# Three low halves of an attention prologue moved from VectorE to GpSimd

## The edit

VectorE made three low halves in single instructions: that of head 0's second query half (64x384) and those of heads 1 and 2 (128x768). GpSimd makes them now. It has the scaling and the subtraction as two instructions, the scaled columns go through a buffer (`scaled`, in the storage of `pt_second[0]`), and each low half is made in two column halves of 384. Head 0's and head 1's come ahead of the first `normalise`; the two column halves of head 2 stand behind the `normalise` of tiles 2 and 3. SyncE's queue has a wait more ahead of its load of raw queries and keys.

```diff
+            sp.wait_ge(first_q_lo, 1)
             sp.wait_ge(first_dots, 4)
             load_raw(2, 0)
...
             pool.wait_ge(first_lo, 2)
+            scaled = pt_second[0][:, 0:2, :].rearrange("p a n -> p (a n)")
+            def lower(to, src, hi, rows, cols, scale, count):
+                nc.gpsimd.tensor_scalar(scaled[rows, cols], src, scale, 1.0, ALU.mult, ALU.mult).then_inc(scaled_made, 1)
+                pool.wait_ge(scaled_made, count)
+                return nc.gpsimd.tensor_tensor(to, scaled[rows, cols], hi, ALU.subtract)
+            def split_lo(h, half, count):
+                c, cols = h % SETS, first_halves[half]
+                pool.wait_ge(hi_made, h + 1)
+                last = lower(q_cross[c][:, cols], raw[h // 2 % 2][h % 2][:, cols], q_main[c][:, cols].bitcast(F32),
+                             slice(0, P), cols, scale_col[:, 0:1], count)
+                if half == 1:
+                    last.then_inc(lo_made, 1)
+            cols = first_halves[1]
+            lower(q_cross[0][0:D, cols], raw[0][0][0:D, cols], q_main[0][0:D, cols].bitcast(F32),
+                  slice(0, D), cols, -SCALE, 1).then_inc(lo_made, 1)
+            pool.wait_ge(lo_made, 1)
+            split_lo(1, 0, 2)
+            split_lo(1, 1, 3)
+            pool.wait_ge(lo_made, 2)
...
                 normalise(n, j)
+                if n in (2, 3):
+                    split_lo(2, n - 2, n + 2)
...
-                    .then_inc((first_q_lo, lo_made)[half], 1)
+                    .then_inc(first_q_lo, 1)
...
                 clamp(n, n)
-                if n == 0:
-                    split_lo(1)
...
-                if n == 4:
-                    split_lo(2)
...
             first_queries(0)
-            first_query_lo(1)
             first_queries(1)
```

More of the change, by code:

```diff
@@ L167, in bucket_attention_and_two_mlps @@
         first_q_lo = sem("first_q_lo")
+        scaled_made = sem("scaled_made")
         act_setup = sem("act_setup")
```

## What the kernel has to compute

```python
q_bits = (np.einsum('bhsd,dk->bhsk', q, proj) > 0)
k_bits = (np.einsum('bhsd,dk->bhsk', k, proj) > 0)
mask = q_bucket[:, :, :, None] == k_bucket[:, :, None, :]
scores = np.where(mask, scale * np.matmul(q, k.transpose(0, 1, 3, 2)), -1000000000.0)
attn = softmax(scores)
x = matmul(attn, v)                  # to 1536 x 512
h = x @ w_in; g = P(h) / Q(h); x = g @ w_out
h2 = x @ w_in2; g2 = h2 * clip(h2 + 3, 0, 6) / 6
out = g2 @ w_out2
```

## The kernel as it stood

| What | Before |
|---|---|
| median of three runs | 748.52 us (747.99 to 750.46) |
| the profiled execution: its time, its span | 748.35 us, 746.6 us |
| TensorE busy | 739.5 us, 99% |
| VectorE busy | 477.8 us, 64% |
| ScalarE busy | 435.7 us, 58% |
| GpSimd busy | 171.8 us, 23% |
| TensorE busy from 0 to 9, 9 to 20, 20 to 40 us | 7.53, 9.73, 19.58 us |

### Profiler output for the unedited kernel

How to read it: one execution, slowest core, us unless ns; L and a number is a source line. 1 busy time by engine, 2 the same in 40 slices (tenths; PEclk the granted TensorE clock), 3 DMA queues, 4 the chain that set the end, 5 groups by cost and what they waited for, 6 DMA issues and landing times.

```text
span 746.6 us, 10926 instructions
## 1 busy us (share of the span) xinstructions
PE 739.5 (99%) x3724; PEld 584.4 (78%) x3724; DVE 477.8 (64%) x897; ACT 435.7 (58%) x785; POOL 171.8 (23%) x176
## 2 busy tenths in 40 slices
PE   9999999999999999999999999999999999999997
PEld 4676777767667888888888888888888888888886
DVE  7987887878678888898889898732223222242223
ACT  5877787778678887776668888732212122221211
POOL 3444454555414452000000444510000000000000
PEclk9999999999999999999999999999999999999999
DMA  7465644553102332000000323300001000010001
GB/s 191 110 162 134 161 121 122 131 125 81 35 1 73 97 97 73 1 0 0 0 0 0 113 86 108 91 28 0 1 1 56 0 0 0 0 57 0 1 1 57
DMA packets 35002, 43.22 MB, mean 58 GB/s; under 512 B 4160, under 2 KB 23312, under 8 KB 34960
## 3 DMA queue, kind: packets, MB, share of 16 engines
q1 hardware_dynamic: 34640, 42.15, 20.9%
q10 hardware_dynamic: 320, 0.53, 0.3%
HBM read 26.61 MB, written 3.15 MB: 40 GB/s over the span
## 4 chain that ended last, share of the span: by engine, by line
PE 96%; DVE 2%; DMA 1%; ACT 0%; POOL 0%; issue 0%; SPq 0%; DVEq 0%; POOLq 0%
PE y_ps L1026 35%; PE h_ps L949 12%; PE h_ps L951 12%; PE h_ps L950 12%; PE t_ps L911 9%; PE o_ps L929 8%; PE s_ps L901 4%; PE s_ps L897 4%; PE p_ps L873 1%; DMA raw<-in_q 1%; PE p_ps L929 1%; DVE probs L665 1%; POOL k_cross L405 0%; ACT probs L453 0%; DVE pt_first L680 0%
## 5 line engine op out<-in xcount | busy, mean ns | idle before, releaser
L778 DVE SCALAR_TENSOR_TENSOR t_abs<-t_abs,h_ps 128x512 f32<-128x512 f32 x48 | 33.0, 688 | 187.3 <-ACT t_abs L535 187.3
L949 PE MATMUL h_ps<-x_hi,slot 128*128 (+1 forms) x384 | 149.8, 390 | 0.0
L950 PE MATMUL h_ps<-x_lo,slot 128*128 (+1 forms) x384 | 149.4, 389 | 0.0
L951 PE MATMUL h_ps<-x_hi,slot 128*128 (+1 forms) x384 | 149.4, 389 | 0.0
L535 ACT ACTIVATE t_abs<-h_ps,three_col 128x512 f32<-128x512 f32 x48 | 33.1, 689 | 192.1 <-PE h_ps L951 192.1
L419 POOL TENSOR_TENSOR slot<-w_raw,slot 128x512 fp32r<-128x512 f32 x64 | 81.7, 1294 | 206.7 <-ACT slot L479 206.7
L1026 PE MATMUL y_ps<-g_hi,slot 128*128 128x512 f32 x384 | 126.1, 389 | 0.0
L1026 PE MATMUL y_ps<-slot,g_hi 128*128 128x512 f32 x384 | 118.2, 389 | 0.0
L412 POOL TENSOR_SCALAR probs<-probs,row_inv 128x768 f32<-128x768 f32 x96 | 86.6, 907 | 107.4 <-DVE row_inv L670 107.4
L453 ACT ACTIVATE probs<-probs,least 128x768 f32<-128x768 f32 x96 | 89.9, 937 | 18.1 <-DVE probs L665 17.4
L665 DVE TENSOR_SCALAR_CACHE_REDUCE probs<-s_ps 128x768 f32<-128x768 f32 x96 | 91.6, 955 | 3.5 <-PE s_ps L901 1.7
(11 more groups left out here) (85 smaller groups left out, 1101.4 us busy)
## 6 DMA issues: line engine op xcount, KB each, us to landing
w_raw<-in_moe_w_in SPq DMA_DIRECT2D x32, 256.0 KB, 2.6
w_raw<-in_moe_w_out SPq DMA_DIRECT2D x32, 256.0 KB, 2.7
raw<-in_q SPq DMA_DIRECT2D x16, 192.0 KB, 3.1
v_nat<-in_v SPq DMA_DIRECT2D x16, 192.0 KB, 3.2
raw<-in_k SPq DMA_DIRECT2D x15, 192.0 KB, 3.3
k_main<-q_main SPq DMA_DIRECT2D x15, 192.0 KB, 2.6
k_cross<-q_main SPq DMA_DIRECT2D x15, 192.0 KB, 3.0
k_cross<-q_cross SPq DMA_DIRECT2D x15, 192.0 KB, 3.5
```

Source lines behind the costliest of these rows:

```text
L949: mm(h_ps[b][:, :], w_hi, x_hi[:, kt, cols], start=(kt == 0), stop=False)
L950: mm(h_ps[b][:, :], w_hi, x_lo[:, kt, cols], start=False, stop=False)
L951: last = mm(h_ps[b][:, :], w_lo, x_hi[:, kt, cols], start=False, stop=(kt == KT - 1))
```

## On the chip

The edit hardly moved the run time (+0.27%).

The changed kernel took 750.87 us (median of 17 runs, 749.37 to 754.15) against 748.56 us before (17 runs, 747.99 to 750.73). The ratio is 1.0027 with a 95% interval of 1.0016 to 1.0038: about 0.3% slower. The profiled execution took 749.37 us with a span of 747.6 us; before, 748.35 us and 746.6 us. So it is the quickest of the 17, and its trace shows 1.0 of the 2.3 us. One run of the kernel before, beside the experiments, took 1256.72 us at a mean TensorE clock of 0.575 and is left out of every comparison as a slow run.

A forecast was written before the change was run, and what follows sets the result against it. TensorE's unbroken run, started by head 1's low keys, was taken to set the end. Tile 6 1.6 us later, less 0.40 us and about as much again, was put at net about 0.9 us: 749.4 us, range 748.2 to 751.2.

The forecast's parts named there:

- The transfer of head 1's low keys moves from 12.64 to about 14.25 us: SyncE queue: GpSimd makes head 1's low half in two serial pairs of about 1.65 us, so the store goes out later.
- The pairs of scaling and subtraction: GpSimd, per column half of 384: subtraction 1.12 us, scaling an estimated 0.5 us, about 1.65 us a pair.
- Head 1's first tile (tile 6) moves by 1.6 us, to 21.6 us: TensorE's start of head 1, waiting for its low keys, moves from 19.99 to about 21.6 us.
- the 7.35 us between that transfer's issue and TensorE's start: From issue of head 1's low-key store at 12.64 us to tile 6 at 19.99 us, in the kernel before.
- Tiles 0 to 5 were to come earlier: Start of the kernel: three instructions leave VectorE, the larger two 1.02 and 1.54 us, so these tiles come earlier.
- Some of it comes back, net 0.9 us: TensorE's 0.40 us wait for VectorE at 23.31 us goes, with about as much slower pace; net about 0.9 us later.
- Head 2's low half still lands before it is needed: Made on GpSimd between the normalisations, head 2's low half was to be in time; no delay was priced.
- The two engines stretching each other, pairs of 2.2 us, priced at 751.3 us: GpSimd and VectorE slow each other, tile 6 another 1.7 us back, near 751.3 us; slower outcome given 0.13.

## Looking back

### Why the prediction was right, and the term that it lacked

**The outcome.** The forecast was no change beyond 0.3%, at 749.4 us in a range of 748.2 to 751.2 us. Measured were 750.87 us, ratio 1.0027 (1.0016 to 1.0038). The main cause is the late low half of head 1: GpSimd has it 1.6 us later than VectorE had, so TensorE stands idle for 2.01 us before head 1 instead of 0.91 us. That costs 0.8 to 1 us in runs at the full clock, and in twelve of 17 runs another 1.5 us, because TensorE's clock drops behind the idle stretch. With head 1's low half alone put back to VectorE the kernel took 748.38 us, against 749.21 us for the kernel before in the same comparison (ratio 0.9985, 0.9967 to 1.0002), although all the other added GpSimd work stayed. With head 1's low half alone moved it took 750.09 us (ratio 1.0016); six of those 12 runs were at the full clock, with a median of 749.25 us against 748.49 us for such runs of the kernel before. The forecast met the runs at the full clock (median of five 749.49 us); the overall median lies 1.5 us above it, through a clock loss that stands in no term of the forecast. That the range and the 0.3% still held it is in part luck.

**"The transfer of head 1's low keys moves from 12.64 to about 14.25 us": right.** It went out at 14.26 us. The pairs of scaling and subtraction were put at 1.65 us each and take about 1.66 us (10.89 to 12.55 us); the scaling has 0.59 us instead of the estimated 0.5, the subtraction 1.01 instead of 1.12.

**"Head 1's first tile (tile 6) moves by 1.6 us, to 21.6 us": too much.** It started at 21.15 us, 1.16 us late. The prediction carried the 7.35 us between that transfer's issue and TensorE's start over unchanged; it became 6.89 us. Before, the transfer took 4.0 us to land and the upper queries behind it waited for that, up to 16.63 us, 0.49 us after the issue of the key bits had ended. After, it landed in 2.6 us, and the issues of the SyncE queue run one behind the other from 14.26 to 19.87 us. Tiles 0 to 5 were to come earlier: tile 3 did by 0.80 us, tile 5 only by 0.05 us, because the first normalisation now stands behind GpSimd's low halves; tile 6 waits for its transfer either way.

**"Some of it comes back, net 0.9 us": right in kind.** The terms of the prediction, 1.6 us less 0.4 and about 0.4, give 0.8. VectorE no longer has head 2's low half ahead of a clamp, and from tile 6 to tile 8 it goes 0.74 us quicker, so tile 8 is only 0.42 us late (24.03 against 23.61 us). Two terms that the sum did not have brought it to 1.0 us at the end of that trace. Head 3's first tile (tile 18, 43.32 us) is 0.67 us late, 0.25 us more than the tiles before it; where the gap before head 1 was filled with matmuls, the trace names a wait of 0.26 us there for head 3's query bits. Another 0.37 us came near 116 and 142 us, where ScalarE splits weights of the MLPs: in a second traced execution of the changed kernel TensorE waits 0.71 us at the first of these places, for a ScalarE copy that stands behind a split whose weight came late. The traces of the three edited kernels have no such step, so it may belong to the single execution. The net of 1.0 us at the full clock agrees with 0.9 by luck: the mechanism that was forecast left 0.42 us.

**"Head 2's low half still lands before it is needed": right for the change as it ran.** Head 2's first tile started at 29.73 us without a wait. With head 1's low half put back to VectorE, TensorE waited 0.80 us for head 2's query bits at 29.57 us. Whether a low half made by GpSimd costs that is open: in that trace the issue of one load in the same queue took 2.08 us instead of 0.72 us, which is more than the wait.

**The two engines stretching each other, pairs of 2.2 us, priced at 751.3 us (749.4 and 1.7 give 751.1): it did not happen.** The pairs took 1.66 us, GpSimd's subtractions 0.99 to 1.01 us, and VectorE's clamps 0.94 to 0.96 us, as before. The Trainium skill, page "SBUF — State Buffer", section "Who interferes with whom", says that a VectorE instruction with two inputs in SBUF contends with a GpSimd instruction that reads SBUF, and that one with at most one such input, outside the two-port modes, does not. The traces agree: in the kernel before VectorE's low half of head 2, with two such inputs, took 1.54 us beside a normalisation and head 1's 1.02 us without one, and the clamps read PSUM.

**The missing term: TensorE's clock.** The sum priced the wait as lost time only. In a second traced execution of the change the granted clock was 0.53 from 22 to 24 us and 0.62 from 24 to 26 us, that is 1.2 GHz for most of that time and 2.4 GHz around it, right behind the 2.01 us wait. Matmuls of 512 columns took 0.63 to 0.78 us instead of 0.39 to 0.48 us there, and head 2's first tile came 1.45 us later than in the first trace (31.18 against 29.73 us). The missing clock of the two stretches is 2 x 0.47 and 2 x 0.38 us, an estimated 1.7 us. The Trainium skill, page "TensorE: Matmul & The Clock Gate", section "Terms", puts the penalty of a throttled clock at about the throttled time times one less the share of pulses passed; the trace agrees, with 1.45 us seen against these 1.7 us. Across the 17 runs the difference between the two kinds is 751.02 less 749.49, 1.5 us. Three matmuls on constants in the gap, with the transfers and GpSimd's work left as they were, held the mean clock at 0.999 or 1.0 in 12 of 12 runs and the time at 749.51 us.

**The sum as it should have been.** About 1.0 us for late starts net of VectorE's relief, and 1.5 us in twelve of 17 runs: 748.56 + 1.0 + 1.5 is 751.1 us, near the median of those twelve (751.02 us) and of all (750.87 us).

### What to carry to other kernels

An instruction moved to an engine that is free can still be the head of a chain: look up who waits for its result first, and only then how busy the two engines are. VectorE was at 64% and GpSimd at 23%, but the low half of head 1 was the one thing that the SyncE queue, and behind it TensorE, was waiting for. Where a wait of TensorE grows, price it twice, as lost time and as a possible drop of the clock behind it; and if the wait cannot be shortened, matmuls on constants in it can save the second part, as they did here (749.51 us).

### What was not expected of the hardware

The same kernel with the same 2.01 us wait of TensorE lost its clock in some executions and not in others: twelve of 17 in the change, six of 12 with only head 1 moved. Waits of 0.91 us (before) and 1.05 us (head 1 put back) stood in kernels that held the clock in 25 of 28 and in 12 of 12 runs; where the clock fell in the other three runs of the kernel before was not traced. So a single trace can miss this cost altogether, as the first one did; the mean granted clock of all runs, 0.997 against 1.0, was what gave it away.
